# Three passes of a two-layer MLP in five unrolled chunks of 464 tokens, for eight of 288 in loops

## The chip, the cores and the metric

One NeuronCore of one Trainium2 chip runs the kernel. The metric is the device time of one execution in microseconds (us), lower is better. The kernel before was timed in three runs.

## What is computed

An attention over four batches of 576 tokens and eight heads of 64 (a downsampled full attention plus a local one of seven neighbours), then a gated MLP (512 to 1536 to 512) and a squared-ReLU MLP (512 to 2048 to 512) on the 2304 tokens:

```python
x = attn_out.transpose(0, 2, 1, 3).reshape(B * S, H * D)       # 2304 x 512
h1 = silu(x @ w_gate) * (x @ w_val);  y = h1 @ w_out            # 1536 hidden
h2 = maximum(y @ w_in, 0.0) ** 2;     out = h2 @ w_out2         # 2048 hidden
```

All is float32. Each product of the MLPs is made of three matmuls: an operand is split into a high part (rounded to `fp32r`) and the low rest, and high by high, high by low and low by high are added up in PSUM.

## The kernel before, in words

Tokens lie on the free axis (the moving operand), features on the 128 partitions. The weights of both MLPs don't fit at once, so each MLP is done in two halves of its hidden features, four **passes** in all: passes 0 and 1 are the halves of the gated MLP (6 hidden tiles of 128 each, `NF`), passes 2 and 3 those of the other (8 each). A pass goes through all tokens in eight chunks of `CH` = 288 tokens. For each chunk TensorE makes the hidden tiles ("in" tiles: for a gated pass a gate tile and a value tile of 4 weight tiles x 3 matmuls each, for the others one tile of 4 x 3) and then four output tiles of `NF` x 3 matmuls. `split_products` (L810) issues the three matmuls of one 128x128 weight tile, at L814, L815 and L816.

So a chunk of a gated pass has 72 weight tiles (216 matmuls), one of the other kind 64 (192 matmuls). Passes 1 to 3 have 8 x (216 + 192 + 192) = 4800 matmuls.

The other engines serve these tiles. ScalarE (ACT) reads the gate (Silu, L1002) or the ReLU tile (L1008), writes the high part of the hidden tile (`h_hi`, L1015 or L1018), and at the turn of a pass the high parts of the next pass's weights (L979). VectorE (DVE) multiplies (L1175, L1180), writes the low part (`h_lo`, L1206), adds output tiles into `ypart` (L1193, L1195) and splits weights (L558). GpSimd (POOL) writes the low part of y in pass 1 (L572) and, at the turn from pass 2 to 3, the low parts of the weights (L558). SyncE (SP) issues all DMAs: the split x of a chunk from DRAM (`load_x`, L363), the split y to DRAM in pass 1 (L340), weights through a ring of three staging buffers (`load_unit`, L377), and results (L402).

Engines run in order and wait on semaphores that count tiles. `h_hi` and `h_lo` are single buffers: the high part of the first hidden tile of a chunk waits until the output tiles of the chunk before are done. `xin` has two buffers of one chunk each. PSUM has eight banks. In passes 1 to 3 the tiles of a chunk rotate over half as many banks as the chunk has tiles.

Pass 0 of a batch runs inside the attention of the next batch, slot by slot, in a `Fori` loop (a loop in the instruction stream, not unrolled) of three iterations, and pass 0 of the last batch follows alone. Passes 1 to 3 then run each as a `Fori` of three pairs of chunks and one unrolled pair, in which the weights of the next pass are loaded and split slot by slot (`pair_of_chunks`). Nothing in them is planned by a cost model: the order of each engine is the order of its program.

Of the kernel before, what the change touches and what calls it, by code (L numbers as in the profile page):

```python
# [64 lines left out]
IN_BASE = [CHUNKS * sum(NF[:i]) for i in range(4)]  # L65
# [34 lines left out]
def mlp_kernel(nc, qT, kT, v, w1_in, w1_out, w2_in, w2_out, out):  # L100
    ctx = ExitStack()
    with ctx:
# [10 lines left out]
        x_dram = nc.dram_tensor("x_split", [CHUNKS, P, 2, KT, CH], F32).ap()  # L113
        y_dram = nc.dram_tensor("y_split", [CHUNKS, P, 2, KT, CH], F32).ap()
# [32 lines left out]

        score_ps = [ps_bank(f"score_ps{i}") for i in range(2)]
# [15 lines left out]
        s_xin = [sem(f"s_xin{i}") for i in range(2)]  # L164
# [38 lines left out]
        s_res = sem("s_res")  # L203

# [3 lines left out]
        def in_tile(ps, it, cp, f):  # L208
            return IN_BASE[ps] + NF[ps] * (2 * it + cp) + f

        def out_tile(ps, it, cp, m):
            return 4 * (CHUNKS * ps + 2 * it + cp) + m


# [72 lines left out]
        RELU_CREDIT = max(NF)  # L287
# [58 lines left out]
        def load_x(sp, ps, it, cp, wait_in):  # L346
            src = x_dram if gated(ps) else y_dram
            if wait_in is not None:

                sp_wait(sp, s_in, wait_in)  # L350
            if ps == 0:

                for i in range(2):
                    sp_wait(sp, s_stored[i], 16 * PAIRS * (it + 1))
            if ps == 1:

                for i in range(2):
# [36 lines left out]
        def store_result(sp, it, cp, m0, m1):  # L394
            c = 2 * it + cp

            sp_wait(sp, s_y, 4 + out_tile(3, it, cp, m1 - 1) + 1)
            if isinstance(c, int):
                src = ypart[:, (c * MT + m0) * CH:(c * MT + m1) * CH]
            else:  # L400
                src = ypart[:, bass.ds((c * MT + m0) * CH, (m1 - m0) * CH)]
            sp.dma_start(out[batch_at(c, 1), :, m0:m1, :].rearrange("o p m t -> p (o m t)"), src)\  # L402
              .then_inc(s_res, 16)

        def sp_pass(sp, ps, it):

            last = isinstance(it, int) and it == BATCH - 1
            if last and ps == 3:
                store_result(sp, it, 0, 0, MT)
                for m in range(MT):  # L410
                    store_result(sp, it, 1, m, m + 1)
                return
            nps, nit = (ps + 1, 0) if last else (ps, it + 1)
            if last:
                for i in range(RAW):
                    load_unit(sp, nps, i)
            load_x(sp, nps, nit, 0, in_tile(ps, it, 0, NF[ps] - 1) + 1)
            if ps == 1:
                for m in range(MT):
                    store_y(sp, it, 0, m)  # L420
            if ps == 3:
                store_result(sp, it, 0, 0, MT)
# [12 lines left out]
        @block.sync
        def _(sp):
# [9 lines left out]
            load_x(sp, 0, 0, 1, None)  # L446
            with sp.Fori(0, BATCH - 1) as it:
# [3 lines left out]
                load_x(sp, 0, it + 1, 1, in_tile(0, it, 1, NF[0] - 1) + 1)  # L451
            sp_pass(sp, 0, BATCH - 1)
            for ps in range(1, 4):
                with sp.Fori(0, BATCH - 1) as it:
                    sp_pass(sp, ps, it)
                sp_pass(sp, ps, BATCH - 1)

            sp.wait_ge(s_res, 16 * (CHUNKS - 1 + MT))

            for i in range(2):  # L460
                sp.wait_ge(s_qk[i], QK_LOAD * (2 * BATCH + 1))
                sp.wait_ge(s_vwin[i], WINDOW_LOAD * (2 * BATCH + 1))
            sp.wait_ge(s_vgrp, 32 * (PAIRS * BATCH + 1))
# [97 lines left out]
        def pool_mlp(g, ps, it, cp, j):  # L561
            if j < NF[ps] - 1 and ps == 0:
                gi = in_tile(ps, it, cp, j)
# [3 lines left out]
            if j >= NF[ps] and ps == 1:  # L567
                m = j - NF[ps]
                yt = out_tile(0, it, cp, m)
                g.wait_ge(s_yhi, yt + 1)  # L570
                half = split_half(m % 2)
                nc.gpsimd.tensor_tensor(half[:, 1, :], ypart_at(it, cp, m), half[:, 0, :].bitcast(F32),  # L572
                                        ALU.subtract).then_inc(s_ylo, 1)
            if ps == 2 and isinstance(it, int) and it == BATCH - 1 and cp == 1:
                for i in range(len(UNITS[ps + 1])):
                    if split_slot(ps + 1, i) == j and weight_lo_on_pool(ps + 1, i):
                        pool_weight(g, ps + 1, i)

        def ypart_at(it, cp, m):
            first = ((2 * it + cp) * MT + m) * CH  # L580
            return ypart[:, first:first + CH] if isinstance(it, int) else ypart[:, bass.ds(first, CH)]

        @block.gpsimd
        def _(g):
# [27 lines left out]
            credits = sb("credits", [P, 6])  # L612
# [4 lines left out]
            g.memset(credits[:, 4:5], 0.0).then_inc(s_rread, RELU_CREDIT)  # L617
# [7 lines left out]
            with g.Fori(0, BATCH - 1) as it:  # L625
                for slot in range(SLOTS):
                    pool_mlp(g, 0, it, slot // 10, slot % 10)
                    pool_attention(g, it + 1, slot)
            for ps in range(3):
                if ps == 1:  # L630
                    with g.Fori(0, BATCH - 1) as it:
                        for cp in range(2):
                            for j in range(NF[ps] + MT):
                                pool_mlp(g, ps, it, cp, j)
                for cp in range(2):
                    for j in range(NF[ps] + MT):
                        pool_mlp(g, ps, BATCH - 1, cp, j)
# [125 lines left out]
        def relu_count(gi):  # L763

            return RELU_CREDIT + gi - IN_BASE[2] + 1

        def bank_order(ps, it):

            if ps == 0 and not isinstance(it, int):
                return [i % 3 for i in range(15)] + [1]  # L770
            tiles = len(psum_tiles(ps))
            return [i % (tiles // 2) for i in range(tiles)]

        def mlp_bank(ps, it, pos):
            banks = mlp_ps + score_ps + [trans_ps, local_ps, tail_ps]
            return banks[bank_order(ps, it)[pos]][:, 0:CH]
# [529 lines left out]
```

## Time and profile before

| | |
|---|---|
| median of 3 runs | 1074.73 us (1074.64 to 1077.41) |
| span of the profiled execution | 1074.5 us, 22182 instructions |
| its own time beside the span | not given apart; the span lies 0.2 us under the median |
| granted TensorE clock, mean over the span | 0.987 |
| TensorE busy | 1038.5 us (97%) |
| VectorE, ScalarE, GpSimd busy | 504.1, 398.3, 219.9 us |
| DMA | 96.31 MB, 90 GB/s over the span |

Matmul records overlap, since matmuls are pipelined: a record of 295 ns doesn't mean that TensorE gives one result every 295 ns. The distance from start to start, called the cadence here, does tell it. Idle time of another engine costs nothing by itself.

### The profile page before, as it was taken

What the parts mean: (1) busy time and instruction counts of PE and PEld (TensorE: products, weight loads), DVE (VectorE), ACT (ScalarE), POOL (GpSimd) and SP (SyncE); (2) the same over time, 40 slices, a digit from 0 to 9 for tenths busy, and PEclk for the clock granted to TensorE, in tenths of its full rate; (3) what the DMA queues carried; (4) which work ended last, traced back from release to release, by engine and by line L of the source; (5) the groups of instructions that cost most, each with busy time, mean ns of one, the idle gap of its engine ahead of it and who ended that gap; (6) DMA issues with size and microseconds to landing.
All of it is one profiled execution on the core that took longest, in us unless ns stands there. A gap on an engine that the chain in (4) does not pass through costs nothing.

```text
span 1074.5 us, 22182 instructions
## 1 busy us (share of the span) xinstructions
PE 1038.5 (97%) x7760; PEld 1005.9 (94%) x7760; DVE 504.1 (47%) x1170; ACT 398.3 (37%) x1184; POOL 219.9 (20%) x284
## 2 busy tenths in 40 slices
PE   5889999999999999999999999999999999999999
PEld 4678888988889999999999999999999999999998
DVE  5776765766576646422222245333333533333333
ACT  4754454454445425422222235222222432222222
POOL 4663343534344311000011111000000420000000
PEclk8989999999999999999999999999999999999999
DMA  5652323232231342422212344111111421111101
GB/s 159 199 164 89 87 68 126 57 97 66 88 99 56 100 148 74 155 78 77 70 66 84 118 142 163 48 53 65 56 68 50 149 69 67 66 66 66 66 25 44
DMA packets 62113, 96.31 MB, mean 90 GB/s; under 512 B 25548, under 2 KB 47340, under 8 KB 58476
## 3 DMA queue, kind: packets, MB, share of 16 engines
q1 hardware_dynamic: 62060, 95.62, 27.2%
q8 instruction: 31, 0.51, 0.2%
q14 instruction: 22, 0.18, 0.1%
HBM read 72.02 MB, written 23.59 MB: 89 GB/s over the span
## 4 chain that ended last, share of the span: by engine, by line
PE 76%; DVE 10%; ACT 6%; issue 4%; SPq 2%; DMA 1%; POOL 0%; DVEq 0%; ACTq 0%; POOLq 0%
PE mlp_ps L814 11%; PE mlp_ps L816 10%; PE mlp_ps L815 10%; PE score_ps L814 7%; PE score_ps L816 7%; PE score_ps L815 7%; PE trans_ps L814 4%; PE trans_ps L816 4%; PE trans_ps L815 4%; ACT probs L907 3%; PE local_ps L742 2%; DVE row_max L1106 2%; DVE buf_b L1165 1%; SPq L281 1%; PE tail_ps L814 1%
## 5 line engine op out<-in xcount | busy, mean ns | idle before, releaser
L814 PE MATMUL mlp_ps<-xin,w_hi 128*128 128x288 f32 x848 | 257.3, 303 | 3.1 <-DVE buf_b L1168 1.8
L815 PE MATMUL mlp_ps<-xin,w_hi 128*128 128x288 f32 x848 | 250.6, 295 | 0.0
L816 PE MATMUL mlp_ps<-xin,w_lo 128*128 128x288 f32 x848 | 249.9, 295 | 0.0
L814 PEld LDWEIGHTS mlp_ps<-xin,w_hi 128*128 128x128 f32 x848 | 159.4, 188 | 8.4 <-issue 4.6
L816 PEld LDWEIGHTS mlp_ps<-xin,w_lo 128*128 128x128 f32 x848 | 160.0, 189 | 0.0
L815 PEld LDWEIGHTS mlp_ps<-xin,w_hi 128*128 128x128 f32 x848 | 159.9, 189 | 0.0
L1008 ACT ACTIVATE buf_a<-mlp_ps 128x288 f32<-128x288 f32 x80 | 32.8, 410 | 231.3 <-PE mlp_ps L816 229.6
L1206 DVE TENSOR_TENSOR h_lo<-buf_b,h_hi 128x288 fp32r<-128x288 f32 x184 | 89.9, 489 | 43.0 <-ACT h_hi L1015 29.0
L1015 ACT ACTIVATE h_hi<-buf_b 128x288 fp32r<-128x288 f32 x96 | 42.5, 443 | 160.1 <-DVE buf_b L1175 160.1
L1180 DVE TENSOR_TENSOR buf_b<-buf_a 128x288 f32<-128x288 f32 x128 | 61.5, 481 | 81.1 <-ACT buf_a L1008 81.0
L814 PE MATMUL score_ps<-h_hi,w_hi 128*128 128x288 f32 x316 | 94.3, 298 | 0.5 <-DVE h_lo L1206 0.5
L815 PE MATMUL score_ps<-h_lo,w_hi 128*128 128x288 f32 x316 | 93.7, 296 | 0.0
L816 PE MATMUL score_ps<-h_hi,w_lo 128*128 128x288 f32 x316 | 93.4, 295 | 0.0
L907 ACT ACTIVATE probs<-score_ps,neg_max 116x122 f32<-116x122 f32 (+1 forms) x196 | 70.2, 367 | 55.7 <-DVE neg_max L1116 46.2
L814 PE MATMUL mlp_ps<-h_hi,w_hi 128*128 128x288 f32 x272 | 85.0, 313 | 1.6 <-DVE h_lo L1206 1.4
L815 PE MATMUL mlp_ps<-h_lo,w_hi 128*128 128x288 f32 x272 | 80.5, 296 | 0.0
L816 PE MATMUL mlp_ps<-h_hi,w_lo 128*128 128x288 f32 x272 | 80.1, 295 | 0.0
L814 PE MATMUL score_ps<-xin,w_hi 128*128 128x288 f32 x248 | 73.4, 296 | 0.0
L815 PE MATMUL score_ps<-xin,w_hi 128*128 128x288 f32 x248 | 73.2, 295 | 0.0
L816 PE MATMUL score_ps<-xin,w_lo 128*128 128x288 f32 x248 | 72.9, 294 | 0.0
L572 POOL TENSOR_TENSOR split<-ypart,split 128x288 fp32r<-128x288 f32 x32 | 25.7, 804 | 217.3 <-ACT split L1024 217.3
L565 POOL TENSOR_TENSOR h_lo<-buf_b,h_hi 128x288 fp32r<-128x288 f32 x40 | 32.9, 822 | 148.0 <-ACT h_hi L1015 148.0
(163 smaller groups left out, 2376.4 us busy)
## 6 DMA issues: line engine op xcount, KB each, us to landing
xin<-y_split SPq DMA_DIRECT2D x16, 1152.0 KB, 5.1
xin<-x_split SPq DMA_DIRECT2D x12, 1152.0 KB, 5.3
y_split<-split SPq DMA_DIRECT2D x32, 288.0 KB, 2.5
q_sb<-qT SPq DMA_DIRECT2D x18, 288.0 KB, 3.2
k_sb<-kT SPq DMA_DIRECT2D x36, 144.0 KB, 3.3
v_grp<-v SPq DMA_DIRECT2D x34, 144.0 KB
x_split<-xin SPq DMA_DIRECT2D x16, 288.0 KB, 2.8
x_split<-split SPq DMA_DIRECT2D x16, 288.0 KB, 2.8
```

Of the source, the lines that this page charges most:

```text
L565: nc.gpsimd.tensor_tensor(h_lo[:, j, :], buf_b[:, j % 2, :], h_hi[:, j, :].bitcast(F32), ALU.subtract).then_inc(s_hlo, 1)
L572: nc.gpsimd.tensor_tensor(half[:, 1, :], ypart_at(it, cp, m), half[:, 0, :].bitcast(F32), ALU.subtract).then_inc(s_ylo, 1)
L742: last = nc.tensor.matmul(o, v_win[0:KW, ring, hh, i, :], probsT[0:KW, par, t * QT:(t + 1) * QT], start=True, stop=True)
L814: nc.tensor.matmul(o, wh, xh, start=first, stop=False)
L815: nc.tensor.matmul(o, wh, xl, start=False, stop=False)
L816: return nc.tensor.matmul(o, wl, xh, start=False, stop=last)
L907: last = nc.scalar.activation(probs[0:rows, buf, t * width:(t + 1) * width], bank[0:rows, t * width:(t + 1) * width], ACT.Exp, bias=neg_ma ...
L1008: nc.scalar.activation(A, mlp_bank(ps, it, j), ACT.Relu)\
L1015: nc.scalar.activation(h_hi[:, j, :], B, ACT.Copy).then_inc(s_hhi, 1)
L1106: nc.vector.tensor_reduce(row_max[0:rows, buf, 0:tiles], bank[0:rows, 0:tiles * width] .rearrange("p (t k) -> p t k", t=tiles), AX.X, ALU. ...
L1180: nc.vector.tensor_tensor(B, A, A, ALU.mult).then_inc(s_h, 1)
L1206: nc.vector.tensor_tensor(h_lo[:, j, :], B, h_hi[:, j, :].bitcast(F32), ALU.subtract)\
```

## The change

Passes 1 to 3 are taken out of the loops and written out in full, in five chunks of 464, 464, 464, 464 and 448 tokens. Pass 0 keeps its eight chunks of 288. The wide buffers (`wh_hi`, `wh_lo`, `wbuf_a`, `wbuf_b`, `wxin`, `wsplit`) are laid over `h_hi`, `h_lo`, `xin`, `buf_a`, `buf_b`, `split` and the attention's buffers, so the first wide load waits for the end of the attention. The PSUM tiles of all three passes rotate over all eight banks. `ypart` and both DRAM scratch tensors now have the tokens as their last axis, so a piece of any width can be cut from them. A wide x load brings 8 rows of 1856 bytes to each partition, where one contiguous row of 9216 bytes came before. The wide x of chunk n is issued once the in tiles of chunk n-2 are done. A result chunk is stored in pieces cut at multiples of 288 tokens, since the output's layout stays. Per chunk the order of the engines is the one of before.

```diff
+WIDE = [464, 464, 464, 464, 448]
+NW = len(WIDE)
...
-        x_dram = nc.dram_tensor("x_split", [CHUNKS, P, 2, KT, CH], F32).ap()
-        y_dram = nc.dram_tensor("y_split", [CHUNKS, P, 2, KT, CH], F32).ap()
+        x_dram = nc.dram_tensor("x_split", [P, 2, KT, TOKENS], F32).ap()
+        y_dram = nc.dram_tensor("y_split", [P, 2, KT, TOKENS], F32).ap()
...
+        wh_hi = late("wh_hi", [P, max(NF), WMAX], early, F32R)
+        wh_lo = late("wh_lo", [P, max(NF), WMAX], early + h_bytes, F32R)
+        wbuf_a = late("wbuf_a", [P, 2, WMAX], old_bufs)
+        wbuf_b = late("wbuf_b", [P, 2, WMAX], old_bufs + buf_bytes)
+        wxin = late("wxin", [P, 2, 2, KT, WMAX], old_attention, F32R)
+        wsplit = late("wsplit", [P, 2, 2, WMAX], old_attention + 4 * 4 * KT * WMAX, F32R)
...
+        def load_wide(sp, ps, c):
+            n = wide_count(ps, c)
+            if n == 0:
+                for i in range(2):
+                    sp.wait_ge(s_stored[i], X_STORES)
+                    sp.wait_ge(s_qk[i], QK_LOAD * (2 * BATCH + 1))
+                    sp.wait_ge(s_vwin[i], WINDOW_LOAD * (2 * BATCH + 1))
+                sp.wait_ge(s_vgrp, 32 * (PAIRS * BATCH + 1))
+                sp.wait_ge(s_pool, 9 * (PAIRS * BATCH + 1))
+            if n >= 2:
+                bps, bc = 1 + (n - 2) // NW, (n - 2) % NW
+                sp.wait_ge(s_in, in_tile(bps, bc, NF[bps] - 1) + 1)
+            if ps == 2:
+                for i in range(2):
+                    sp.wait_ge(s_ystored[i], 32 * (c + 1))
+            src = x_dram if ps == 1 else y_dram
+            sp.dma_start(wxin[:, n % 2, :, :, 0:WIDE[c]].bitcast(F32).rearrange("p a k t -> p (a k) t"),
+                         src[:, :, :, WIDE_AT[c]:WIDE_AT[c] + WIDE[c]].rearrange("p a k t -> p (a k) t"))\
+              .then_inc(s_wxin[n % 2], 16)
...
+            for lo, hi in result_pieces(c):
+                k = lo // CH
+                sp.dma_start(out[k, :, m0:m1, lo - k * CH:hi - k * CH],
+                             ypart_tokens(lo, hi - lo)[:, m0:m1, :]).then_inc(s_res, 16)
...
+        def wide_bank(ps, c, kind, t):
+            return BANKS[WIDE_POS[ps, c, kind, t] % 8][:, 0:WIDE[c]]
...
+        def pe_wide_in(pe, ps, c, f):
+            n, w = wide_count(ps, c), WIDE[c]
+            if f == 0:
+                pe.wait_ge(s_wxin[n % 2], 16 * (n // 2 + 1))
+            if c == 0:
+                pe.wait_ge(s_wlo, UNIT_BASE[ps] + f + 1)
+            _, _, a, _ = UNITS[ps][f]
+            kinds = ("gate", "val") if gated(ps) else ("relu",)
+            for half, kind in enumerate(kinds):
+                wait_wide_bank(pe, ps, c, kind, f)
+                for k in range(KT):
+                    last = split_products(wide_bank(ps, c, kind, f), a + (k * len(kinds) + half) * P,
+                                          (wxin[:, n % 2, 0, k, 0:w], wxin[:, n % 2, 1, k, 0:w]),
+                                          k == 0, k == KT - 1)
+                last.then_inc(s_gate if kind == "gate" else s_in, 1)
...
-            for ps in range(4):
-                if ps:
-                    with pe.Fori(0, BATCH - 1) as it:
-                        pair_of_chunks(ps, it)
-                pair_of_chunks(ps, BATCH - 1)
+            for ps in range(1, 4):
+                for c in range(NW):
+                    for f in range(NF[ps]):
+                        pe_wide_in(pe, ps, c, f)
+                    for m in range(MT):
+                        pe_wide_out(pe, ps, c, m)
```

## Rows read from the trace of the kernel before

**Rows 1.** The page: busy time, TensorE and its clock in 40 slices, chain by engine.
```profile
PE 1038.5 (97%) x7760; PEld 1005.9 (94%) x7760; DVE 504.1 (47%) x1170; ACT 398.3 (37%) x1184; POOL 219.9 (20%) x284
PE   5889999999999999999999999999999999999999
...
PEclk8989999999999999999999999999999999999999
PE 76%; DVE 10%; ACT 6%; issue 4%; SPq 2%; DMA 1%; POOL 0%; DVEq 0%; ACTq 0%; POOLq 0%
```

**Rows 2.** Stretches of passes 1, 2, 3: length, busy per engine, clock, DMA share, GB/s.
```profile
428.00:658.40 230.40, 230.40 (x1730) 230.40 (x1730) 71.85 (x145) 68.71 (x146) 24.46 (x31) 1.00 0.32 110
658.40:867.00 208.60, 207.04 (x1538) 206.34 (x1538) 82.12 (x162) 63.90 (x142) 18.89 (x13) 0.99 0.20 69
867.00:1071.70 204.70, 204.70 (x1537) 204.65 (x1535) 74.27 (x160) 55.85 (x129) 2.87 (x2) 1.00 0.16 58
```

**Rows 3.** Timeline of TensorE in pass 2 (start us, duration us, instruction).
```profile
699.96 0.30 PE L814 MATMUL score_ps<-h_hi,w_hi 128*128 128x288 f32 x1
...
700.36 0.29 PE L814 MATMUL score_ps<-h_hi,w_hi 128*128 128x288 f32 x1
...
700.76 0.30 PE L814 MATMUL score_ps<-h_hi,w_hi 128*128 128x288 f32 x1
```

**Rows 4.** Timeline of TensorE around 857 us, where the clock is low.
```profile
856.76 0.44 PE L816 MATMUL score_ps<-h_hi,w_lo 128*128 128x288 f32 x1
857.00 0.44 PE L814 MATMUL score_ps<-h_hi,w_hi 128*128 128x288 f32 x1
```

**Rows 5.** Timeline of TensorE, attention: the matmul before a transpose, two groups of transposes.
```profile
113.53 0.29 PE L816 MATMUL mlp_ps<-h_hi,w_lo 128*128 128x288 f32 x1
113.66 0.41 PE L704 MATMUL trans_ps<-ident,probs 72*72 72x72 f32 x4
...
119.96 0.56 PE L710 MATMUL trans_ps<-ident,probs 116*122 116x116 f32 x4
```

**Rows 6.** Lines L704 and L710: duration ns min/median/max of one, then starts.
```profile
L704 PE MATMUL trans_ps<-ident,probs x4: 224/226/226, 113.7 to 113.8; 72*72 72x72 f32 x4
...
L710 PE MATMUL trans_ps<-ident,probs x4: 262/262/264, 120.0 to 120.3; 116*122 116x116 f32 x4
```

**Rows 7.** Groups of weight loads by form: busy us, mean ns of one.
```profile
L816 PEld LDWEIGHTS mlp_ps<-xin,w_lo 128*128 128x128 f32 x848 | 160.0, 189 | 0.0
...
L704 PEld LDWEIGHTS trans_ps<-ident,probs 72*72 72x72 f32 x112 | 9.7, 116 | 8.4 <-issue 4.2 <-DVE probs L1098 3.8
```

**Rows 8.** Timeline of TensorE at the end of pass 2.
```profile
853.03 0.29 PE L816 MATMUL mlp_ps<-h_hi,w_lo 128*128 128x288 f32 x1
854.47 0.40 PE L814 MATMUL mlp_ps<-h_hi,w_hi 128*128 128x288 f32 x1 [1.15 <-DVE h_lo L1206]
...
855.40 0.61 PE L814 MATMUL mlp_ps<-h_hi,w_hi 128*128 128x288 f32 x1 [0.27 <-DVE h_lo L1206]
```

**Rows 9.** Timelines of VectorE, then of GpSimd, in the last chunk of pass 2.
```profile
851.24 1.37 DVE L1206 TENSOR_TENSOR h_lo<-buf_b,h_hi 128x288 fp32r<-128x288 f32 x1
852.52 0.45 DVE L1180 TENSOR_TENSOR buf_b<-buf_a 128x288 f32<-128x288 f32 x1
853.08 1.34 DVE L1206 TENSOR_TENSOR h_lo<-buf_b,h_hi 128x288 fp32r<-128x288 f32 x1
...
850.92 1.37 POOL L558 TENSOR_TENSOR w_lo<-raw,w_hi 128x512 fp32r<-128x512 f32 x1 [0.47 <-ACT w_hi L979]
```

**Rows 10.** Groups by form from 400 us on, VectorE and ScalarE: busy us, mean ns.
```profile
L558 DVE TENSOR_TENSOR w_lo<-raw,w_hi 128x1024 fp32r<-128x1024 f32 x10 | 12.1, 1225 | 12.1 <-ACT w_hi L979 12.1
...
L1195 DVE TENSOR_TENSOR ypart<-ypart,tail_ps 128x288 f32 x6 | 2.7, 453 | 11.7 <-PE tail_ps L816 11.7
...
L1018 ACT ACTIVATE h_hi<-buf_a 128x288 fp32r<-128x288 f32 x128 | 57.0, 446 | 6.0
```

**Rows 11.** DMA issues: number, KB each, median us to landing.
```profile
xin<-y_split SPq DMA_DIRECT2D x16, 1152.0 KB, 5.1
...
x_split<-xin SPq DMA_DIRECT2D x16, 288.0 KB, 2.8
```

**Rows 12.** Timeline of TensorE: the last matmuls of the attention.
```profile
366.57 0.36 PE L742 MATMUL tail_ps<-probsT,v_win 122*64 122x116 f32 x2
```

**Rows 13.** Timelines of VectorE and of SyncE's DMA issues at the end.
```profile
1071.93 0.45 DVE L1195 TENSOR_TENSOR ypart<-ypart,trans_ps 128x288 f32<-128x288 f32 x1 [2.75 <-PE trans_ps L816]
...
1072.41 0.34 SPq L402 DMA_DIRECT2D out<-ypart  x1
```

More of the change, by code:

```diff
@@ L64 @@
 NF = [6, 6, 8, 8]
-IN_BASE = [CHUNKS * sum(NF[:i]) for i in range(4)]
+TOKENS = BATCH * SEQ
+WIDE = [464, 464, 464, 464, 448]
+WIDE_AT = [sum(WIDE[:i]) for i in range(len(WIDE))]
+NW = len(WIDE)
+WMAX = max(WIDE)
+LAST_CHUNK = [CHUNKS - 1, NW - 1, NW - 1, NW - 1]
+IN_BASE = [0] + [CHUNKS * NF[0] + NW * sum(NF[1:i]) for i in range(1, 4)]
+OUT_BASE = [0] + [MT * (CHUNKS + NW * (i - 1)) for i in range(1, 4)]
 RAW = 3
@@ L163, in mlp_kernel @@
         s_raw = [sem(f"s_raw{i}") for i in range(RAW)]
-        s_xin = [sem(f"s_xin{i}") for i in range(2)]
+        s_xin = sem("s_xin")
+        s_wxin = [sem(f"s_wxin{i}") for i in range(2)]
         s_pool = sem("s_pool")
@@ L203, in mlp_kernel, with in_tile, out_tile, is_last @@
         s_res = sem("s_res")
+        s_ystored = [sem(f"s_ystored{i}") for i in range(2)]
         block = ctx.enter_context(nc.Block())
[L208 to L212, printed above, removed]
+        def in_tile(ps, c, f):
+            return IN_BASE[ps] + NF[ps] * c + f
+        def out_tile(ps, c, m):
+            return OUT_BASE[ps] + MT * c + m
+        def is_last(ps, c):
+            return isinstance(c, int) and c == LAST_CHUNK[ps]
         FIRST_STEPS = NSTEP * PAIRS + 4
@@ L392, in staged_count @@
             return s_raw[u % RAW], 16 * (len(earlier) + 1)
[L394 to L403, printed above, removed]
@@ L405, in sp_pass, with result_pieces, store_result @@
-        def sp_pass(sp, ps, it):
-            last = isinstance(it, int) and it == BATCH - 1
+        def result_pieces(c):
+            first, end = WIDE_AT[c], WIDE_AT[c] + WIDE[c]
+            cuts = sorted({first, end} | {k for k in range(0, TOKENS, CH) if first < k < end})
+            return list(zip(cuts, cuts[1:]))
+        def store_result(sp, c, m0, m1):
+            sp.wait_ge(s_y, MT + out_tile(3, c, m1 - 1) + 1)
+            for lo, hi in result_pieces(c):
+                k = lo // CH
+                sp.dma_start(out[k, :, m0:m1, lo - k * CH:hi - k * CH],
+                             ypart_tokens(lo, hi - lo)[:, m0:m1, :]).then_inc(s_res, 16)
@@ L418, in sp_pass @@
[L418 to L422, printed above, removed]
+                    load_unit(sp, ps + 1, i)
+            nps, nc_ = (ps + 1, 1) if last else (ps, c + 2)
+            if nc_ == NW:
+                nps, nc_ = ps + 1, 0
+            if nps < 4:
+                load_wide(sp, nps, nc_)
             if last:
-                for i in range(RAW, NF[nps] + 2):
-                    load_unit(sp, nps, i)
@@ L450, in _ @@
                     sp_attention(sp, it + 1, slot, (it + 2) % BATCH)
-                load_x(sp, 0, it + 1, 1, in_tile(0, it, 1, NF[0] - 1) + 1)
-            sp_pass(sp, 0, BATCH - 1)
-            for ps in range(1, 4):
[L454 to L463, printed above, removed]
+                load_x(sp, it + 1, in_tile(0, 2 * it + 1, NF[0] - 1) + 1)
+            for i in range(RAW):
+                load_unit(sp, 1, i)
+            for c in range(2):
+                load_wide(sp, 1, c)
+            for i in range(RAW, len(UNITS[1])):
+                load_unit(sp, 1, i)
+            for ps in range(1, 4):
+                for c in range(NW):
+                    sp_wide(sp, ps, c)
+            n_stores = sum(len(result_pieces(c)) * (MT if c == NW - 1 else 1) for c in range(NW))
+            sp.wait_ge(s_res, 16 * n_stores)
         def pool_adds(g, pr, first, ops):
@@ L566, in pool_mlp, with pool_y_lo, pool_new_weights @@
                                         ALU.subtract).then_inc(s_hlo, 1)
[L567 to L581, printed above, removed]
+        def pool_y_lo(g, c, m):
+            g.wait_ge(s_yhi, MT * c + m + 1)
+            nc.gpsimd.tensor_tensor(wsplit[:, m % 2, 1, 0:WIDE[c]], wide_y(c, m),
+                                    wsplit[:, m % 2, 0, 0:WIDE[c]].bitcast(F32),
+                                    ALU.subtract).then_inc(s_ylo, 1)
+        def pool_new_weights(g, ps, j):
+            for i in range(len(UNITS[ps + 1])):
+                if split_slot(ps + 1, i) == j and weight_lo_on_pool(ps + 1, i):
+                    pool_weight(g, ps + 1, i)
         @block.gpsimd
@@ L763, in relu_count, with bank_order, mlp_bank @@
         def relu_count(gi):
-            return RELU_CREDIT + gi - IN_BASE[2] + 1
-        def bank_order(ps, it):
-            if ps == 0 and not isinstance(it, int):
+            return gi - IN_BASE[2] + 1
+        BANKS = mlp_ps + score_ps + [trans_ps, local_ps, tail_ps]
+        def bank_order(it):
+            if not isinstance(it, int):
                 return [i % 3 for i in range(15)] + [1]
[L771 to L776, printed above, removed]
+            return [i % 8 for i in range(16)]
+        def mlp_bank(it, pos):
+            return BANKS[bank_order(it)[pos]][:, 0:CH]
         def psum_tiles(ps):
@@ L781, in psum_tiles, with wait_bank @@
             return ins + [("out", m) for m in range(MT)]
-        def wait_bank(pe, ps, it, cp, pos):
-            order = bank_order(ps, it)
-            tiles = psum_tiles(ps)
+        WIDE_TILES = [(ps, c, kind, t) for ps in range(1, 4) for c in range(NW) for kind, t in psum_tiles(ps)]
+        WIDE_POS = {tile: i for i, tile in enumerate(WIDE_TILES)}
+        def wide_bank(ps, c, kind, t):
+            return BANKS[WIDE_POS[ps, c, kind, t] % 8][:, 0:WIDE[c]]
+        def wait_bank(pe, it, cp, pos):
+            order = bank_order(it)
+            tiles = psum_tiles(0)
@@ L798, in wait_read, with wait_wide_bank @@
-        def wait_read(pe, ps, it, cp, kind, t, chunks_back):
-            gi = in_tile(ps, it, cp, t) - NF[ps] * chunks_back
+                kind, t = tiles[before[-1]]
+                if kind == "out":
+                    pe.wait_ge(s_y, out_tile(0, 2 * it + cp, t) + 1)
+                else:
+                    pe.wait_ge(s_gread if kind == "gate" else s_h, in_tile(0, 2 * it + cp, t) - NF[0] + 1)
+        def wait_wide_bank(pe, ps, c, kind, t):
+            n = WIDE_POS[ps, c, kind, t]
+            if n >= 8:
+                wait_read(pe, *WIDE_TILES[n - 8])
+            else:
+                wait_read(pe, 0, CHUNKS - 1, *psum_tiles(0)[8 + n])
@@ L1026, in act_mlp @@
-            if part == "hidden" and ps < 3 and isinstance(it, int) and it == BATCH - 1 and cp == 1:
-                for i in range(len(UNITS[ps + 1])):
-                    if split_slot(ps + 1, i) == j:
-                        act_weight(a, ps + 1, i, j)
-        def gate_bank(ps, it, f):
-            return mlp_bank(ps, it, 2 * f)
-        def val_bank(ps, it, f):
-            return mlp_bank(ps, it, 2 * f + 1)
-        def out_bank(ps, it, m):
-            return mlp_bank(ps, it, len(psum_tiles(ps)) - MT + m)
+                elif part == "hidden":
+                    a.wait_ge(s_out, MT + out_tile(0, c, 0))
+                    a.wait_ge(s_h, gi + 1)
+                    nc.scalar.activation(h_hi[:, j, :], B, ACT.Copy).then_inc(s_hhi, 1)
@@ L1181, in dve_mlp @@
-                    if ps > 0:
-                        dve_hidden_lo(d, gi, j, B)
-                if part == 2 and ps == 0 and j == NF[ps] - 1:
+                    d.wait_ge(s_gread, gi + 1)
+                    d.wait_ge(s_in, gi + 1)
+                    nc.vector.tensor_tensor(B, B, val_bank(it, j), ALU.mult).then_inc(s_h, 1)
+                if part == 2 and j == NF[0] - 1:
                     d.wait_ge(s_hlo, 2 + gi)
-                    dve_hidden_lo(d, gi, j, B)
+                    dve_hidden_lo(d, gi, h_lo[:, j, :], B, h_hi[:, j, :])
@@ L1203, in dve_hidden_lo, with dve_new_weights @@
-        def dve_hidden_lo(d, gi, j, B):
+                m = j - NF[0]
+                d.wait_ge(s_out, MT + out_tile(0, c, m) + 1)
+                nc.vector.tensor_copy(ypart_at(c, m), out_bank(it, m)).then_inc(s_y, 1)
+            if part == 1 and is_last(0, c):
+                dve_new_weights(d, 0, j)
+        def dve_new_weights(d, ps, j):
+            for i in range(len(UNITS[ps + 1])):
+                if split_slot(ps + 1, i) == j and not weight_lo_on_pool(ps + 1, i):
+                    d.wait_ge(s_whi, UNIT_BASE[ps + 1] + i + 1)
+                    weight_lo(nc.vector, ps + 1, i)
```

388 lines of the change are left out of this document (213 added, 175 removed).

## The prediction, made before the changed kernel was run

> **What bounds the kernel now.** I began with the page [rows 1]: TensorE is busy in 97% of the span, and it holds 76% of the chain that ended last. From the fifth of 40 slices on it is busy in over 90% of each, at a granted clock of over 0.9. The change touches passes 1 to 3, so I cut those out next, by stretches [rows 2]. Pass 1 takes 230.40 us, and it has 8 x 216 = 1728 matmuls: 133.33 ns each. Pass 3 takes 204.70 us with 1536, the same 133.3 ns. So in both nothing but the cadence of the matmuls counts: VectorE, the next busiest, works 72 of 230 us. Pass 2 takes 208.60 us, 3.8 more than 1536 x 133.33 = 204.8. Together that is 643.7 us, of which 640.0 are 4800 x 133.33 ns. The timeline shows the cadence directly: the L814 matmuls, one in three, start 0.40 us apart, which is 3 x 133.3 [rows 3].
>
> The question is therefore what the 133.3 ns are made of. At 2.4 GHz, 288 columns at one column per cycle are 120.0 ns. That leaves 13.3 ns. If they belong to the matmul, wider matmuls save them; if they belong to the column, they don't.
>
> **What the trace says of the 13.3 ns.** First, where the granted clock is at 1.2 GHz, around 857 us, the matmuls start 0.24 us apart, which is 288 / 1.2 = 240 ns with nothing over [rows 4]. So at that level the extra time hides beside the array, and at 2.4 GHz something else than the array sets the pace. Second, other kinds show a part that doesn't grow with the width. Four transposes of 72 columns last 0.41 us in all, and one lasts 226 ns [rows 5, 6]: (410 - 226) / 3 = 61 ns apart. Four of 116 columns: (560 - 262) / 3 = 99 ns. At two cycles per column these are 60 + 1 and 97 + 2.6 ns. Their price is whole cycles per column plus a small fixed rest, never a share of the columns. Third, is it the next weight load? A 128-column load shows 189 ns, a 72-column one 116 [rows 7]. Yet the L816 matmul ahead of a 72-column transpose still lasts 0.13 us until the next start [rows 5]. A shorter load behind it doesn't shorten it, so the load is not what it waits for.
>
> I take 13.3 ns as fixed per matmul. Only one width of this kind (288) is in the trace, so this is a choice, and the bounds below come from it.
>
> **The sum.** (1) Matmuls. Five chunks hold 3 x 200 = 600 matmuls each (72, 64 and 64 weight tiles, three matmuls each), 3000 for 4800. A matmul of 464 columns takes 193.3 + 13.3 = 206.7 ns, one of 448 takes 186.7 + 13.3 = 200.0. 2400 x 206.7 + 600 x 200.0 = 496.0 + 120.0 = 616.0 us. Against 640.0: **-24.0**, simply 1800 matmuls less at 13.3 ns. Bounds: if all of it grows with the columns, 0. If the whole cost is a floor that a 464-column matmul passes, its cadence is 193.3 + 2.5 (the transposes' rest), 582.9 us in all with 448 alike: -57.1.
>
> (2) The stall at the end of pass 2, 3.8 us. TensorE waits there for `h_lo`, with 1.15 us of idle time at 854.47, and then runs at the low clock [rows 8, 4]. VectorE is late because its subtraction lasts 1.37 us where POOL's weight split runs at the same time, and POOL's lasts 1.37 too [rows 9]. The rhythm of the two is 1.84 us per hidden tile (851.24 to 853.08), while TensorE makes a tile in 12 x 0.1333 = 1.60. Over eight tiles that piles up to about 2 us. In the new chunk of 448 TensorE takes 12 x 0.200 = 2.40 us per tile. POOL's split keeps its 512 columns and its time. VectorE's two operations grow: 1225 ns at 1024 columns against 453 at 288 is 1.05 ns per column [rows 10], so 160 columns more cost 0.17 us each and the rhythm becomes 1.84 + 2 x 0.17 = 2.2 us, under 2.40. The stall goes, and with it the stretch at the low clock: **-3.8**. Bounds: 0 (it stays whole) to -3.8. What is late next there is nothing on TensorE's path. In all other chunks the hand-over from in tiles to output tiles also gains room: from the last in tile to its first use TensorE has (NF - 1) x 3 matmuls, 15 x 0.133 = 2.0 us before and 15 x 0.207 = 3.1 after. The chain across it (multiply, high part, low part) is 0.45 + 0.45 + 0.46 and grows by some 0.5. This cover is what the zero rests on.
>
> (3) The end. The last addition is 0.45 us [rows 13] and grows by 0.17. The last output tile goes out in two DMAs (160 and 288 tokens) where there was one, and an issue takes 0.34 us [rows 13]. **+0.5**. Bounds: +0.2 to +1.
>
> (4) What I put at nothing. The wide x load moves 1856 KB for 1152, in shorter rows. The load of before landed in 5.1 us; a store with rows as short as 1152 bytes moved 288 KB in 2.8 [rows 11]. Even at the second rate it is 18 us. It is issued two chunks ahead, and a chunk is 192 x 0.2067 = 40 us or more. The first two wait for the end of the attention, whose last matmuls start at 366.57 us [rows 12], and pass 1 starts at 428: some 60 us of cover. SP now issues the first three weight units of pass 2 behind the y stores of chunk 3, some 3 us into the last chunk; ScalarE wants the first at 24 x 0.2 = 4.8 us, so it may wait a little, with two chunks' worth of room ahead of TensorE. In pass 0 only the x load has shorter rows; it has half a batch of cover. Removing the loops: pass 1 has taken three loop branches and still shows 230.40 us, not a tenth over its matmuls [rows 2], so a branch costs TensorE nothing here and its absence gives nothing. The Trainium skill's page "Runtime: NRT & Kernel Launch", section "Instruction fetch mechanics", says that a taken branch can force a fetch before execution goes on. By it the unrolling itself would gain; the row shows no such gain to be had.
>
> Sum: -24.0 - 3.8 + 0.5 = -27.3. The profiled execution's span is 1074.5 and the median 1074.73, 0.2 apart, so I make no correction: **1047.4 us**, said as 1047.5. Its own range is 1045 to 1052 (the stall staying whole, the end dearer).
>
> **The rivals.**
> A. The 13.3 ns grow with the columns, all but a fixed 2.5 as in the transposes. For it: only 288 is ever seen, and a limit on how fast 4-byte columns are read would also hide at 1.2 GHz. Against it: two transposes of different width don't show a share. Then a 464-column matmul takes 2.5 + 464 x 0.4543 = 213.3, one of 448 206.0; 635.5 us, so -4.5 - 3.8 + 0.5: 1067 us, and 1071.4 with no fixed part at all. Beside it stands a rule: the Trainium skill, "TensorE: Matmul & The Clock Gate", section "Back-to-back issue gap", gives N / 2.4 + 2.5 ns. The row has 133.3 where it gives 122.5. By that rule as it stands the 1800 matmuls saved are worth 4.5 us, about this rival's time.
> B. The 133.3 ns are a floor set by the weight path. A wide matmul passes it: -57.1 - 3.3, 1014 us. Against it: the short weight load above.
> C. A new stall takes a part back: `h_hi` and `h_lo` stay single, and each of 15 chunks starts with ScalarE and VectorE behind. Half a microsecond each, or two stretches at the low clock on top: 1055 us. Against it: pass 1 of before shows no such stall with less room.
> D. Slower. The extra time is paid per block of columns no wider than 288, so a 464-column matmul pays it twice: 220.0 ns, 448: 213.3. That is 656.0 us, +16.0 - 3.3: 1087 us. It decides from 1.6 such payments per matmul on (a cadence of 215 ns). For it: nothing; no wider one is in the trace to exclude it.
>
> **How the numbers follow.** The forecast gets 0.69, A 0.13, B 0.07, C 0.06, D 0.05. The range must hold the forecast, C and A (0.88 together): 1044 to 1072. Leaving out A would leave 0.25 outside. Some 0.3% (3.2 us) is what a measurement of this kernel can tell from no change. All but D and the end of A near 1071.4 are faster by more: faster 0.91, same 0.04, slower 0.05.
>
> **What would show each step.** The wide L814 matmuls starting 0.62 us apart (3 x 206.7) show the first term right; 0.64 is A, 0.587 B, 0.66 D. Pass 1 should last 4 x 216 x 0.2067 + 216 x 0.2 = 221.8 us for 230.4, passes 2 and 3 197.1 each. At the end of pass 2 no wait for `h_lo` longer than 0.3 us and no stretch of low clock past 400 us; VectorE's subtraction there still reads about 1.4 us beside POOL. TensorE waiting for `wxin` at a chunk's start, or for `w_lo` in a first chunk, would show the fourth part wrong. What would make the forecast wrong is above all a cadence other than 207 ns.

## The result and the profile after

The changed kernel takes 1095.84 us (1095.23 to 1096.61, four runs) against 1074.81: a ratio of 1.0188, interval 1.0174 to 1.0203. It is 1.9% slower, where 1047.5 us were forecast and 1072 was the upper end. Its profiled execution took 1095.23 us with a span of 1093.4. In every execution on record whose span is given, the time is 1.7 to 1.9 us above the span. So the profiled execution of the kernel before (span 1074.5) was itself some 1.5 us over its median, and the medians lie 21.0 us apart where the spans lie 18.9. What follows goes by the spans.

The page of the changed kernel, against [rows 1]:

```profile
PE 1031.3 (94%) x5960; PEld 931.3 (85%) x5960; DVE 475.6 (43%) x1002; ACT 369.0 (34%) x1038; POOL 215.8 (20%) x271
...
PE   5779999999999999999999959999999599999998
...
PEclk9889999999999999999999988999999799999999
```

The matmuls are 1800 fewer, as the change says. TensorE's slices of 9 now have two holes at 5, and the clock is below 9 in the same slices. The stretches of the three passes against [rows 2], and behind them the last chunk of pass 1 and of pass 2 (columns as there):

```profile
428.50:673.00 244.50, 230.68 (x1082) 205.35 (x1081) 65.45 (x98) 57.92 (x96) 22.50 (x19) 0.97 0.27 98
673.00:889.40 216.40, 204.16 (x963) 181.71 (x961) 69.52 (x102) 54.43 (x93) 18.70 (x12) 0.97 0.20 68
889.40:1089.80 200.40, 200.40 (x961) 179.98 (x959) 64.08 (x100) 46.85 (x81) 2.41 (x1) 1.00 0.15 51
610.40:673.00 62.60, 48.78 (x217) 43.19 (x216) 18.54 (x27) 15.95 (x27) 4.66 (x4) 0.86 0.36 128
834.80:889.40 54.60, 42.36 (x194) 37.51 (x192) 16.74 (x20) 16.10 (x27) 17.54 (x11) 0.87 0.29 98
```

Pass 1 is 14.1 us longer than before, pass 2 7.8 longer, pass 3 4.3 shorter. With 0.6 before pass 1 and 0.7 at the end that is the 18.9 between the spans (the first matmul of pass 1 starts at 427.96 us before and 428.52 after, the last one ends 2.66 and 3.33 us before the span's end). The holes are the last chunks of passes 1 and 2. TensorE's timeline there, against [rows 8]:

```profile
648.90 0.74 PE L883 MATMUL score_ps<-wh_hi,w_hi 128*128 128x448 f32 x1 [9.22 <-ACT wbuf_b L1112]
654.12 0.47 PE L883 MATMUL score_ps<-wh_hi,w_hi 128*128 128x448 f32 x1 [1.49 <-DVE wh_lo L1307]
657.74 0.74 PE L883 MATMUL score_ps<-wh_hi,w_hi 128*128 128x448 f32 x1 [2.74 <-DVE wh_lo L1307]
...
866.60 0.74 PE L883 MATMUL mlp_ps<-wh_hi,w_hi 128*128 128x448 f32 x1 [9.83 <-DVE wh_lo L1307]
```

At each turn there is a wait of over 9 us, then smaller ones, and most of the matmuls between them run at the low clock: 0.373 us from start to start (649.82 to 652.06), which is 448 / 1.2. One step further back from the first wait, ScalarE's timeline in the same chunk:

```profile
621.58 0.62 ACT L1071 ACTIVATE w_hi<-raw 128x512 fp32r<-128x512 f32 x1
647.79 0.63 ACT L1071 ACTIVATE w_hi<-raw 128x512 fp32r<-128x512 f32 x1 [25.60 <-DMA raw<-w_in]
648.33 0.53 ACT L1112 ACTIVATE wbuf_b<-score_ps 128x448 f32<-128x448 f32 x1
```

ScalarE split three weight units, then stood for 25.60 us before the fourth, waiting for a DMA. Its queue is in order, so the gate tiles that TensorE had long made lay unread; the first output tile needs the PSUM bank of the third of them, which ScalarE reads at 648.33. The DMA was late because it was issued late, as SyncE's timeline shows:

```profile
613.71 1.88 SPq L437 DMA_DIRECT2D raw<-w_in  x3
639.72 0.57 SPq L418 DMA_DIRECT2D wxin<-y_split  x1
640.33 11.63 SPq L437 DMA_DIRECT2D raw<-w_in  x5
```

Three units at 613.7, the wide x load at 639.7, and only then, at 640.3, the fourth unit. ScalarE starts on it 7.5 us later; in the kernel before, these units landed 2.7 us (median) after their issue. So most of the wait is the late issue; 4.8 us of it are the slower landing, right behind the wide load. In the change `load_wide(sp, nps, nc_)` stands ahead of the units from the fourth on. At a turn nc_ is 1, so n = 5 + 1 = 6 for pass 2, and it waits for the in tiles of chunk n - 2 = 4: the last chunk's own. In the kernel before, the load ahead of these units is that of `cp` = 0, which waits for the chunk before the last, and the other load stands behind them.

The rest of the gap to the forecast is in every chunk. The L883 matmuls, one in three, against [rows 3]:

```profile
700.22 0.37 PE L883 MATMUL mlp_ps<-wh_hi,w_hi 128*128 128x464 f32 x1
...
700.85 0.38 PE L883 MATMUL mlp_ps<-wh_hi,w_hi 128*128 128x464 f32 x1
...
701.48 0.37 PE L883 MATMUL mlp_ps<-wh_hi,w_hi 128*128 128x464 f32 x1
```

They start 0.63 us apart, where the forecast said 0.62 and rival A 0.64. By chunk it is 210.5 ns (45.47 us for the 216 matmuls of the second chunk).

### The profile page after: what moved, and what is told of

It reads as the page before. It is cut to its first block, busy times and chain, and to the rows that moved or that the text cites. A ratio compares the mean times of both kernels' runs of the same rounds, so it can differ in the third digit from the quotient of the medians.

```text
span 1093.4 us, 16764 instructions
## 1 busy us (share of the span) xinstructions
PE 1031.3 (94%) x5960; PEld 931.3 (85%) x5960; DVE 475.6 (43%) x1002; ACT 369.0 (34%) x1038; POOL 215.8 (20%) x271
## 4 chain that ended last, share of the span: by engine, by line
PE 75%; DVE 10%; ACT 6%; issue 4%; DMA 2%; SPq 2%; POOL 0%; DVEq 0%; ACTq 0%; POOLq 0%
PE mlp_ps L883 10%; PE mlp_ps L885 10%; PE mlp_ps L884 10%; PE score_ps L883 5%; PE score_ps L885 5%; PE score_ps L884 5%; PE trans_ps L883 3%; PE trans_ps L885 3%; PE trans_ps L884 3%; PE local_ps L883 3%; PE tail_ps L883 3%; PE tail_ps L885 3%; PE local_ps L885 3%; PE local_ps L884 3%; PE tail_ps L884 3%
## 5 line engine op out<-in xcount | busy, mean ns | idle before, releaser
L883 PE MATMUL mlp_ps<-xin,w_hi 128*128 128x288 f32 x336 | 106.2, 316 | 4.4 <-DVE buf_b L1278 3.3
L1322 DVE TENSOR_TENSOR wbuf_b<-wbuf_a 128x464 f32<-128x464 f32 (+1 forms) x80 | 53.2, 664 | 112.2 <-ACT wbuf_a L1122 112.2
L884 PE MATMUL mlp_ps<-xin,w_hi 128*128 128x288 f32 x336 | 100.0, 298 | 0.0
L885 PE MATMUL mlp_ps<-xin,w_lo 128*128 128x288 f32 x336 | 99.8, 297 | 0.0
L883 PE MATMUL mlp_ps<-wxin,w_hi 128*128 128x464 f32 (+1 forms) x240 | 89.2, 372 | 0.0
L885 PE MATMUL mlp_ps<-wxin,w_lo 128*128 128x464 f32 (+1 forms) x240 | 89.1, 371 | 0.0
L884 PE MATMUL mlp_ps<-wxin,w_hi 128*128 128x464 f32 (+1 forms) x240 | 88.9, 370 | 0.0
L1307 DVE TENSOR_TENSOR wh_lo<-wbuf_b,wh_hi 128x464 fp32r<-128x464 f32 (+1 forms) x110 | 73.0, 663 | 30.4 <-ACT wh_hi L1116 21.4
L883 PEld LDWEIGHTS mlp_ps<-xin,w_hi 128*128 128x128 f32 x336 | 64.1, 191 | 9.7 <-issue 4.8
L884 PEld LDWEIGHTS mlp_ps<-xin,w_hi 128*128 128x128 f32 x336 | 64.3, 191 | 0.0
L885 PEld LDWEIGHTS mlp_ps<-xin,w_lo 128*128 128x128 f32 x336 | 64.1, 191 | 0.0
L883 PE MATMUL mlp_ps<-wh_hi,w_hi 128*128 128x464 f32 (+1 forms) x120 | 46.3, 386 | 12.2 <-DVE wh_lo L1307 12.2
L883 PE MATMUL score_ps<-wh_hi,w_hi 128*128 128x464 f32 (+1 forms) x110 | 42.5, 387 | 13.8 <-ACT wbuf_b L1112 9.2
L1207 DVE TENSOR_TENSOR probs<-probs,inv_sum 116x488 f32<-116x488 f32 (+2 forms) x80 | 53.3, 666 | 2.8
L883 PE MATMUL score_ps<-wxin,w_hi 128*128 128x464 f32 (+1 forms) x140 | 52.0, 372 | 0.0
L884 PE MATMUL score_ps<-wxin,w_hi 128*128 128x464 f32 (+1 forms) x140 | 51.8, 370 | 0.0
## 6 DMA issues: line engine op xcount, KB each, us to landing
wxin<-x_split SPq DMA_DIRECT2D x4, 1856.0 KB, 10.1
```

The source lines that it names most:

```text
L883: nc.tensor.matmul(o, wh, xh, start=first, stop=False)
L884: nc.tensor.matmul(o, wh, xl, start=False, stop=False)
L885: return nc.tensor.matmul(o, wl, xh, start=False, stop=last)
L1207: nc.vector.tensor_tensor(pv, pv, inv_sum[0:rows, buf, 0:tiles].unsqueeze(2) .to_broadcast([rows, tiles, width]), ALU.mult).then_inc(s_nor ...
L1307: nc.vector.tensor_tensor(lo, B, hi.bitcast(F32), ALU.subtract).then_inc(s_hlo, 1)
L1322: nc.vector.tensor_tensor(B, A, A, ALU.mult).then_inc(s_h, 1)
```

## The experiments

The theories: **Q**, the order of SyncE's queue makes both stalls; **W**, the wide tiles or the longer code do. For the cadence, a fixed 13.3 ns (**F**), rival A, a floor of the weight path (**L**), or something that goes by width or by the rows' addresses.

**e1: the units first.**

```diff
-            if nps < 4:
-                load_wide(sp, nps, nc_)
             if last:
                 for i in range(RAW, NF[ps + 1] + 2):
                     load_unit(sp, ps + 1, i)
+            if nps < 4:
+                load_wide(sp, nps, nc_)
```

> The changed kernel, but at a pass turn SyncE issues the weight units before the wide x load that waits for the last chunk's own in tiles. Theory Q (order of SyncE's queue): the last chunk of pass 1 took 62.65 us where 216 matmuls at 201.2 ns are 43.5, that of pass 2 54.64 where 192 are 38.6; both excesses (19.2 and 16.0) go, less at most 2 us, and the time falls from 1095.8 to about 1061 to 1063. TensorE's waits for wh_lo and wbuf_b (9.8, 9.2, 2.7 us) are gone, and so are the stretches of low clock near 643 and 861 us. Theory W (the wide tiles themselves make ScalarE and VectorE late at a turn, or the longer code does): the stalls stay, at least 1085 us. In both the cadence of the 464-column matmuls stays 210.5 ns.

Measured: 1060.14 us (1059.44 to 1061.23), ratio to before 0.9861 (0.9845 to 0.9877), 0.9 under the 1061 to 1063 of Q. The three passes, by stretches:

```profile
427.50:653.10 225.60, 225.60 (x1083) 202.72 (x1082) 65.58 (x98) 58.07 (x96) 22.51 (x19) 1.00 0.30 106
653.10:853.60 200.50, 200.50 (x961) 180.15 (x960) 65.23 (x102) 54.67 (x93) 18.71 (x12) 1.00 0.21 73
853.60:1054.20 200.60, 200.60 (x961) 179.98 (x959) 64.08 (x100) 46.86 (x81) 2.41 (x1) 1.00 0.15 51
```

TensorE is busy in all of all three, at the full clock. Of the 35.8 us between this span and that of the changed kernel, 34.7 lie in the two last chunks, and 1.0 ahead of pass 1, where the two kernels are the same. One move of two lines turns 1.9% slower into 1.4% faster. Q holds.

**e10: the same at the first turn alone**, with `units_first = last and ps == 1` choosing the order.

> The changed kernel with the weight units ahead of the wide x load at the turn from pass 1 to 2 alone. Theory Q: the last chunk of pass 1 falls from 62.65 to 43.7 us and that of pass 2 keeps its 54.6, so 1095.8 - 19 = 1077. If both stalls had one common cause elsewhere, either both stay (1096) or both go (1060).

Measured: 1077.28 us, ratio 1.0016 (1.0006 to 1.0027). The last chunks of pass 1 and pass 2:

```profile
609.55:653.25 43.70, 43.70 (x217) 40.54 (x216) 18.76 (x27) 16.21 (x27) 4.67 (x4) 1.00 0.54 183
814.94:870.16 55.22, 42.94 (x194) 37.96 (x192) 16.75 (x20) 16.09 (x27) 17.54 (x11) 0.85 0.29 97
```

The stalls are separate. The first costs 62.6 - 43.7 = 18.9 us. The second costs 54.6 - 38.8 = 15.8 in the changed kernel (38.8 is the same chunk in e1). TensorE's idle time is 62.6 - 48.8 = 13.8 us of the first and 54.6 - 42.4 = 12.2 of the second; the other 5.1 and 3.5 are matmuls that run longer, at the low clock.

**e2: the same fault put into the kernel before.** At the turns from pass 1 and 2, `load_x(..., 1, ...)` stands ahead of the units from the fourth on.

> The kernel before, with nothing wide in it, but at the turns from pass 1 to 2 and from 2 to 3 the x load of the next pass's second chunk is put ahead of the fourth weight unit in SyncE's queue; it waits for the in tiles of the last chunk. Theory Q: ScalarE waits some 10 to 15 us for the fourth unit at each turn and TensorE stalls by 8 to 18 us at each, stretches of low clock included: 1090 to 1110 us. Theory W: it needs the wide tiles, so the time stays within 3 us of 1074.7.

Measured: 1104.54 us, ratio 1.0267 (1.0250 to 1.0284), inside the 1090 to 1110 of Q. TensorE's two longest waits by kind, SyncE's queue, and ScalarE at the fourth unit:

```profile
PE mlp_ps L818 <- DVE h_lo L1210: 10.9, 3, 8.0
PE score_ps L818 <- ACT buf_b L1006: 7.1, 1, 7.1
```
```profile
606.95 1.41 SPq L377 DMA_DIRECT2D raw<-w_in  x3
...
650.28 0.33 SPq L363 DMA_DIRECT2D xin<-y_split  x1
650.65 9.57 SPq L377 DMA_DIRECT2D raw<-w_in  x5
...
656.37 0.63 ACT L983 ACTIVATE w_hi<-raw 128x512 fp32r<-128x512 f32 x1 [17.30 <-DMA raw<-w_in]
```

The same picture with nothing wide in it, and a wait of 17.3 us where 10 to 15 were expected. W falls.

**e3: all but the width.** e1 with `WIDE = [288] * 8`.

> As e1, with eight chunks of 288 in place of five of 464 and 448: unrolled code, the new buffers, the new DRAM layout and all eight PSUM banks, but the old width. It tells what all but the width does. Theory Q: 1071 to 1076 us, passes 1 and 3 at 133.3 ns per matmul; so whatever e1 gains over this is the width. Theory W in its form of the longer code: stalls at the turns, above 1080 us.

Measured: 1076.62 us (ten runs), ratio 1.0014 (1.0004 to 1.0024): its times spread over 1075.07 to 1078.99 and its median is 0.6 us over my range. The interval doesn't hold 1, but the 0.14% lies below the 0.3% that I took as what can be told from no change, and the three passes take 642.7 us against 643.7. Pass 1 is that of before:

```profile
427.69:658.08 230.39, 230.39 (x1730) 230.39 (x1729) 71.57 (x145) 66.64 (x144) 24.77 (x31) 1.00 0.32 104
```

So the unrolling, the shared buffers, the new layout and the eight rotating banks together bring nothing and cost at most 0.24%, and what e1 gains over e3 (16.5 us) is the width.

**e4 to e7: other widths**, all e1 with other `WIDE`, rows 2048 bytes apart, and `wbuf_a`, `wbuf_b` moved behind the larger `wh_lo`.

```diff
-WIDE = [464, 464, 464, 464, 448]
+WIDE = [512, 448, 464, 480, 400]   # e4
+WIDE = [256, 512, 512, 512, 512]   # e5
+WIDE = [384, 384, 512, 512, 512]   # e6
+WIDE = [496, 512, 432, 416, 448]   # e7
```

> As e1, with chunks of 512, 448, 464, 480 and 400 tokens and buffers of 512 columns, so that five widths can be read in one trace and 464 columns also with rows 2048 bytes apart for 1856. Theory A1 (the rest beyond a fixed 13.3 ns comes from rows that start on odd multiples of 64 bytes): 464 columns fall to 206.7 ns, and 512, 480, 448, 400 show 226.7, 213.3, 200.0, 180.0. Theory A2 (the rest grows with the width, whatever the rows' distance): 464 stays 210.5, 448 at 201, and 480 and 512 show at least 217.5 and 232. Time within 4 us of e1 by either.

e4 measured: 1054.94 us, ratio 0.9806 (0.9790 to 0.9822), 5.2 us under e1 where both theories said within 4. Neither A1 nor A2: 464 fell by 1.6 ns of the 3.8 that A1 says, 448 and 480 show 202.6 and 216.7 for its 200.0 and 213.3, and 512 (226.9) and 400 (180.0) show no growth at all. The five chunks of pass 1, TensorE alone (216 matmuls each):

```profile
428.75:477.76 49.01, 49.01 (x219) 1.00 0.27 94
477.76:521.53 43.77, 43.77 (x217) 1.00 0.25 90
521.53:566.66 45.13, 45.13 (x217) 1.00 0.22 79
566.66:613.48 46.82, 46.82 (x218) 1.00 0.24 87
613.48:652.36 38.88, 38.88 (x217) 1.00 0.57 202
```

> As e4, with chunks of 256, 512, 512, 512 and 512 tokens. In e4 the widths 400 and 512 (and 288 in every run) cost the columns at 2.4 GHz and 13.3 ns, while 448, 464 and 480 cost 15.6 to 16.7 ns more than the columns. Theory F (13.3 ns fixed per matmul, at any width that is free of that irregularity): 256 columns at 120.0 ns, 512 at 226.7; passes 1 to 3 take 616.0 us and the whole about 1050. Theory L (a floor of the weight path near 131 to 133 ns): 256 columns stay at 131 to 133, which is 600 x 12 ns = 7 us more, about 1057.

e5 measured: 1049.39 us (1049.10 to 1049.65), ratio 0.9746 (0.9730 to 0.9763). The matmuls of 256 and of 512 columns in its timeline, one in three:

```profile
432.87 0.28 PE L883 MATMUL score_ps<-wxin,w_hi 128*128 128x256 f32 x1
...
433.23 0.28 PE L883 MATMUL score_ps<-wxin,w_hi 128*128 128x256 f32 x1
```
```profile
520.12 0.39 PE L883 MATMUL local_ps<-wxin,w_hi 128*128 128x512 f32 x1
...
520.79 0.39 PE L883 MATMUL local_ps<-wxin,w_hi 128*128 128x512 f32 x1
```

0.36 us for three is 120.0 ns, 106.7 + 13.3; by chunks 512 columns take 43.52 us / 192 = 226.67, 213.3 + 13.3. From 256 to 512 columns the rest doesn't move. F holds at these widths. L falls (it wanted 131 or more at 256), and A with it (it would give 118.8 and 235.1).

> As e4, with chunks of 384, 384, 512, 512 and 512 tokens. Theory F: 384 columns at 173.3 ns, passes 1 to 3 take 616.0 us, about 1050 in all, 10 under e1 and some 5 under e4. If 384 is one of the irregular widths (175.5 to 177 ns): 1052 to 1054.

e6 measured: 1050.04 us, ratio 0.9755 (0.9738 to 0.9771); 384 columns at 173.3 ns. e5 and e6 can't be told apart.

> As e4, with chunks of 496, 512, 432, 416 and 448 tokens, one look for the cadences alone. If the irregular widths are a band between 400 and 512, then 416, 432 and 496 all show 15 to 17 ns beyond their columns; if they are single ones, some of the three show 13.3 (186.7, 193.3, 220.0 ns). 448 repeats e4: 202.6 ns.

e7, one run, 1054.73 us: 416 at 186.7 ns (40.32 us / 216), 432 at 195.8, 448 at 202.6, 496 at 223.4. Its chunk of 416 (TensorE alone):

```profile
567.69:608.01 40.32, 40.32 (x218) 1.00 0.27 94
```

That is neither of the two expectations as they stood. The band begins above 416, whose mean is free of the excess; the five widths tried from 432 to 496 all have it, and 512 doesn't. Widths between those weren't tried.

**e8 and e9: 464 and 448 again, with other row distances** (`WMAX` = 512 and 480).

> e1 with its widths (464 and 448), but every row of the wide buffers 2048 bytes from the next for 1856. e4 showed 208.9 ns for 464 columns where e1 shows 210.6. Theory D (the rows' distance makes that 1.6 ns): 464 at 208.9, 448 at 202.6, and 2400 x 1.65 ns = 4.0 us less than e1, 1056. Theory N (the neighbouring chunks' widths do): 464 stays 210.5, 1060 as e1.

e8 measured: 1062.53 us, ratio 0.9875 (0.9859 to 0.9892). D expected 1056 and N 1060, and neither fits: 464 columns take 210.0 ns and 448 take 206.7, for the 208.9 and 202.6 that the same widths at the same distance took in e4, and for 210.5 and 202.3 in e1. The starts at 464 alternate between 205 and 215 ns:

```profile
520.88 0.37 PE L884 MATMUL mlp_ps<-wxin,w_hi 128*128 128x464 f32 x1
521.08 0.38 PE L885 MATMUL mlp_ps<-wxin,w_lo 128*128 128x464 f32 x1
521.30 0.37 PE L883 MATMUL mlp_ps<-wxin,w_hi 128*128 128x464 f32 x1
521.50 0.38 PE L884 MATMUL mlp_ps<-wxin,w_hi 128*128 128x464 f32 x1
```

> As e8 with rows 1920 bytes apart (a multiple of 128 bytes, not of 256). One look for the cadence: 208.9 ns at 464 columns if any multiple of 128 bytes does it, 210.5 if only the large power of two does, another value if each distance has its own.

e9, one run, 1058.31 us: 464 at 209.4, a value of its own.

## Why the prediction was wrong, point by point

**The step that failed is the fourth, what I put at nothing.** It said of the wide x load "It is issued two chunks ahead" (it is issued after the in tiles of chunk n - 2, at a turn 74 us ahead of its use in the changed kernel, so the load itself was in time), and of the weight units of pass 2 that ScalarE "may wait a little". I looked at when the load of chunk 1 is needed, and at the first three units. I didn't work out what that load waits for at a turn (chunk n - 2 is the last chunk itself) and what is queued behind it: nine weight units that ScalarE wants from the second hidden tile on. That is 18.9 + 15.8 = 34.7 us, measured by e1 and e10, for my zero. The place was not among my rivals: C, the nearest, is a stall by another cause and at 7.5 us. Nor would the signs that I gave for this part have found it: TensorE waits nowhere in passes 1 to 3 for `wxin` or `w_lo`, but for `wh_lo` and `wbuf_b`. Without these stalls the measured 1060.14 us of e1 are inside the range; the stalls alone put the time outside it and turned faster into slower.

**The matmul term** was right in kind and too large, the second thing that failed, worth 10.7 us. Before, 4800 matmuls took 640.0 us. In e1, where nothing waits, 3000 take 225.6 + 200.5 + 200.6 = 626.7: -13.3 for -24.0, and inside my bounds of 0 and -57.1. The choice of a fixed 13.3 ns holds from 256 to 416 columns and at 512, as e5, e6 and e7 show: there the whole term is as I worked it out, 195.86 + 25.93 + 197.14 + 197.17 = 616.1 us in e5. It doesn't hold at the two widths of this change, whose rests are 17.2 (464) and 15.6 (448). No row of before could show it, since 288 was the only width. The lower bound of the term has a slip: by its own rule (columns and 2.5 ns) 2400 x 195.8 + 600 x 189.2 are 583.5 us, so -56.5 for -57.1; nothing hangs on it.

**The stall at the end of pass 2** is gone when the units come first: in e1 the last chunk of pass 2 takes 38.84 us, that of pass 3, with no weights to split, 38.83. -3.8 was right. The working was off in one thing. I expected VectorE's subtraction still at 1.4 us beside POOL; e1 shows (VectorE, then POOL)

```profile
827.68 0.62 DVE L1322 TENSOR_TENSOR wbuf_b<-wbuf_a 128x448 f32<-128x448 f32 x1 [1.07 <-ACT wbuf_a L1122]
828.41 0.62 DVE L1307 TENSOR_TENSOR wh_lo<-wbuf_b,wh_hi 128x448 fp32r<-128x448 f32 x1
...
826.50 1.29 POOL L617 TENSOR_TENSOR w_lo<-raw,w_hi 128x512 fp32r<-128x512 f32 x1 [1.14 <-ACT w_hi L1071]
```

With 2.43 us between tiles POOL has finished (827.79) before the next subtraction starts (828.41), and the two no longer meet. In e3, at 288, the last chunk of pass 2 still takes 28.3 us for 25.6.

**The end** cost 0.7 us for 0.5, and the removed loops nothing that e3 can tell. The wide load landed in 10.1 and 7.4 us, under my 18.

The sum by what was measured, on the spans: 1074.5 - 13.3 - 3.8 + 34.7 + 0.7 + 0.6 (the later start of pass 1) = 1093.4, as read. The 0.6 wasn't followed up; in the profiles of the other versions, whose code ahead of pass 1 does the same work, this start lies anywhere from 427.5 to 429.9 us.

Rivals: A, B and D are excluded by e5 (256 at 120.0, 512 at 226.7; D would put 240.0 there). The sign that came out is D's, by a mechanism that I didn't list. The rule of the Trainium skill ("TensorE: Matmul & The Clock Gate", "Back-to-back issue gap") has the right form, a fixed part beside the columns. The section gives it for a matmul apart from its weight load, which my rival A passed over. Its 2.5 ns don't hold for these `fp32r` matmuls: 256 and 512 columns are 109.2 and 215.8 ns by it, an estimate, and the rows have 10.8 more in both.

A version that beats both kernels came out: e5, 1049.39 us, 2.5% under the kernel before.

## What to carry to other kernels

When a load is moved or its count changes, write down for every DMA in the in-order queue what it waits for and what stands behind it, at the edges of the loops above all: a prefetch that waits for its own chunk holds up everything queued after it, and units wanted sooner go first. A stall of 10 us at a turn also costs the stretch at the low clock behind it, here 5.1 and 3.5 us. Where a fixed cost per matmul is the target, try more than one width on the chip: 512 columns was cleaner than 464, and four full chunks with a small one ahead of them beat five even ones.

## What the runs showed of the hardware that was not expected

The time of an `fp32r` matmul (128x128 weights, a new weight load for each) beyond its columns at 2.4 GHz, from chunk times divided by matmuls:

| columns | ns | beyond columns | run |
|---|---|---|---|
| 256, 288, 384, 400, 416, 512 | 120.0, 133.3, 173.3, 180.0, 186.7, 226.7 | 13.3 in each | e5, before, e6, e4, e7, e5 (the chunks of 512 in e4 and e7 read 226.8 to 226.9) |
| 432 | 195.8 | 15.8 | e7 |
| 448 | 202.3, 202.6, 206.7 | 15.6 to 20.0 | e1 and e9, e4 and e7, e8 |
| 464 | 208.9, 209.4, 210.0, 210.5 | 15.6 to 17.2 | e4, e9, e8, e1 |
| 480, 496 | 216.7, 223.4 | 16.7 | e4, e7 |

From 432 to 496 columns the mean is 2 to 7 ns too long, by an amount that is steady within a kernel but differs between kernels with the same width and row distance (e4 and e8). In most of them the starts jitter, but the 448 of e8, the slowest, are even (206 to 207 ns), and the 416 of e7 jitter between 184 and 190 with an exact mean. What sets it stays open. It isn't the width and the row distance alone, nor with them the buffers' addresses: e4 and e8 have all three alike, and differ in the widths of the other chunks. Nor is it the neighbouring chunk alone: in e4 and e7 448 columns stand beside different widths and take 202.6 in both. Also open is what the 13.3 ns are; they hide at 1.2 GHz in both widths seen there: 288 columns take 0.24 us, and in the changed kernel 448 take 0.373, 448 / 1.2.
